# Three of the four indirect transfers of a group wait for VectorE's work on the next tile

### What does this kernel compute?

```python
k = v = mean_4x4(kv) @ w_sr
x = softmax(q @ k.T / sqrt(C)) @ v
for layer in (1, 2):
    e = argmax(x @ w_gate)                       # one expert per token
    y = relu(x @ w1[e]) @ w2[e]
    x = gate[e] * y                              # layer 2 also times sigmoid(x @ w_output_gate)[e]
```

### What does the change do?

Only layer 1's transfers (r.n == 2, those to y_bucket) are changed. Transfer 2 waits for the third h_lo of tile 2gc + 5 in place of the second up-projection. Transfers 1 and 3 get waits of their own, for the first and the fourth h_lo of that tile, each with one increment of scatter_go. Transfer 0 and the transfers of attention (r.n == 1) stay as they were.

```diff
+                elif r.n == 1:
+                    wait(pool, up_done, i - NIT, HP * UNROLL, HP * (2 * gc + 5) + 2)
                 else:
-                    wait(pool, up_done, i - NIT if r.n == 1 else i, HP * UNROLL, HP * (2 * gc + 5) + 2)
+
+                    wait(pool, h_lo_done, i, HP * UNROLL, HP * (2 * gc + 5) + 3)
                 wait(pool, r.halved, i, 4, 2 * gc + h + 1)
                 pool.sem_inc(r.scatter_go, 1)
                 for s in range(h * SUB, (h + 1) * SUB):
+                    if r.n == 2 and s % SUB:
+
+                        wait(pool, h_lo_done, i, HP * UNROLL, HP * (2 * gc + 5) + 1 + 3 * h)
+                        pool.sem_inc(r.scatter_go, 1)
                     nc.gpsimd.indirect_dma_start(
```

### What did one profiled run look like?

One profiled execution on the slowest core, in us unless ns is written; L12 is line 12 of the kernel. 1 busy time (PEld: TensorE's weight loads), 2 busy tenths in 40 slices (PEclk: granted clock), 3 DMA queues, 4 the chain that ended last, 5 costly groups with the idle time before them and its releaser, 6 DMA issues. The chain is left out here.

```text
span 1846.5 us, 53440 instructions
## 1 busy us (share of the span) xinstructions
PE 1820.1 (99%) x15316; PEld 1799.0 (97%) x15316; DVE 1358.5 (74%) x3535; ACT 1195.0 (65%) x2533; POOL 856.0 (46%) x1019
## 2 busy tenths in 40 slices
PE   8999999999999999999999999999999999999998
PEld 7999999999999999999999999999999999999998
DVE  7778888888888787777878778876555555555555
ACT  4777777777777665666656666655666666666664
POOL 6467764477775443444434444334333333333333
PEclk9999999999999999999999999999999999999999
DMA  8245442145542432222262222262211116251111
GB/s 332 103 152 191 168 150 77 56 152 190 174 168 101 133 69 64 53 54 57 57 182 53 54 57 56 52 188 50 68 46 46 46 46 178 67 156 46 46 46 35
DMA packets 246844, 185.49 MB, mean 100 GB/s; under 512 B 177429, under 2 KB 204180, under 8 KB 243168
## 3 DMA queue, kind: packets, MB, share of 16 engines
q1 hardware_dynamic: 221440, 133.74, 25.7%
q0 software_dynamic: 25312, 50.64, 7.3%
HBM read 71.79 MB, written 87.59 MB: 86 GB/s over the span
## 5 line engine op out<-in xcount | busy, mean ns | idle before, releaser
L1790 DVE SCALAR_TENSOR_TENSOR h_lo<-psum,h_hi 128x512 fp32r<-128x512 f32 x800 | 548.4, 688 | 316.9 <-ACT h_hi L1578 311.5
L1578 ACT ACTIVATE h_hi<-psum 128x512 fp32r<-128x512 f32 x800 | 476.2, 596 | 420.9 <-PE psum L1365 418.8
L1071 POOL DMA_INDIRECT out<-rows x200 | 196.4, 982 | 366.6 <-DVE rows L1811 328.4
L435 POOL DMA_INDIRECT y_bucket<-kv_store,place x200 | 197.3, 986 | 355.0 <-DVE place L388 301.2
L1365 PE MATMUL psum<-x_hi,w_split 128*128 128x256 f32 x1600 | 333.7, 285 | 4.8 <-DVEq L1871 2.2
L1365 PE MATMUL psum<-x_hi,w 128*128 128x256 f32 x1600 | 332.4, 283 | 1.9 <-DMA w<-w_table 1.2
L1382 PE MATMUL psum<-h_hi,w 128*128 128x256 f32 x1600 | 305.9, 277 | 0.0
L435 POOL DMA_INDIRECT x_bucket<-rows,place x192 | 190.7, 993 | 233.6 <-DVE place L388 153.5
L1365 PEld LDWEIGHTS psum<-x_hi,w_split 128*128 128x128 f32 x1600 | 265.8, 189 | 5.8 <-issue 4.8
L1365 PEld LDWEIGHTS psum<-x_hi,w 128*128 128x128 f32 x1600 | 263.9, 188 | 2.5 <-DMA w<-w_table 1.4
L1382 PEld LDWEIGHTS psum<-h_hi,w 128*128 128x128 f32 x1600 | 256.6, 188 | 0.0
(11 more groups left out here) (181 smaller groups left out, 4385.5 us busy)
## 6 DMA issues: line engine op xcount, KB each, us to landing
w_table<-w_split SPq DMA_DIRECT2D x64, 512.0 KB, 4.0
w_raw<-in_moe_w SPq DMA_DIRECT2D x64, 256.0 KB, 4.5
kv_store<-in_kv SPq DMA_DIRECT2D x24, 512.0 KB, 10.8
q_in<-in_q SPq DMA_DIRECT2D x48, 256.0 KB, 2.8
w<-w_table SPq DMA_DIRECT2D x12, 1024.0 KB, 6.8
w_split<-w_table SPq DMA_DIRECT2D x8, 1024.0 KB, 6.2
kv_hi<-w_table SPq DMA_DIRECT2D x5, 1024.0 KB
y_bucket<-kv_store,place POOLq DMA_INDIRECT x200, 2.6
```

Source lines behind the costliest of these rows:

```text
L435: nc.gpsimd.indirect_dma_start(r.bucket[:, :], bass.IndirectOffsetOnAxis(r.place[:, g, s:s + 1], 0), r.rows[:, g, s, :], None, bounds_chec ...
L1071: nc.gpsimd.indirect_dma_start(out[:, :], bass.IndirectOffsetOnAxis(rows[:, g, s, ID:ID + 1], 0), rows[:, g, s, 0:D].bitcast(F32), None, b ...
L1578: nc.scalar.activation(h_hi[:, p, :], bank[p][:, :], ACT.Relu).then_inc(h_hi_done, 1)
L1790: nc.vector.scalar_tensor_tensor(h_lo[:, p, :], bank[p][:, :], 0.0, h_hi[:, p, :].bitcast(F32), ALU.max, ALU.subtract).then_inc(h_lo_done, 1)
```

### How long did it take before?

| what | value |
|---|---|
| median of three runs | 1844.49 us (1843.98 to 1847.72) |
| profiled execution | 1848.29 us, span 1846.5 us |
| TensorE (PE) busy | 1820.1 us, 99% |
| VectorE (DVE) busy | 1358.5 us, 74% |
| ScalarE (ACT) busy | 1195.0 us, 65% |
| GpSimd (POOL) busy | 856.0 us, 46% |
| y_bucket transfers (L435) | 200, 986 ns each, 197.3 us |
| granted TensorE clock | 0.998 of full |

### What did the forecast say?

Layer 1 was taken as bound by TensorE, busy 592.81 of 600 us. No work is removed and later transfers were to land in time, so 0 us, up to 1 us either way: 1844.8 us, 8 in 10 between 1842 and 1848.5.

### What happened to the run time?

New time over old: 1.0028, so close to no change.

The changed kernel took 1852.23 us (median of 16 runs, 1848.19 to 1856.22), the kernel before 1846.67 us in the runs beside it. The ratio is 1.0028, with a 95% interval of 1.0019 to 1.0037: slower by about 5.2 us (0.0028 of 1846.67).

What follows compares the result with a forecast made beforehand.

Steps and rivals of the forecast that it cites:

- At most 7.2 us is there to win in layer 1, so TensorE sets the pace.: Layer 1, 690 to 1290 us: TensorE is busy 592.81 of 600 us, leaving at most 7.2 us to win.
- Of TensorE's idle time only the 1.7 us on onehot can descend from a transfer.: Layer 1: only 1.7 us on onehot can come from transfers; VectorE stood 11.0 us, five times, before overwriting rows.
- The second transfer moves by 0.1 to 0.3 us, since its h_lo is done before it would start.: GpSimd's second transfer: its h_lo is done at 1004.11, before the start at 1004.43, so it moves 0.1 to 0.3 us.
- The fourth transfer moves by some 1.4 us, and the third by about as much.: GpSimd's fourth transfer waits for the h_lo ending at 1008.01, starting some 1.4 us later; the third moves about as much.
- The second lands 2.6 us after its start, 0.7 us before it must.: Second transfer: at a median of 2.6 us it lands at 1007.3, before VectorE writes behind the h_lo ending at 1008.01.
- The third and fourth have time enough.: Last two transfers of a group: they have until one tile later, about 5.9 us, and would land near 1011.2.
- As the strongest way to slower, VectorE's five waits could become fifteen, 1850 us.: Late-landing transfers start later still; VectorE's five waits become fifteen, giving 1850 us; slower by over 0.2% has chance 0.11.
- No contention between GpSimd and VectorE to win back.: VectorE's h_lo takes 0.69 us both beside the fourth transfer and in its place at 1003.42, so nothing to win.
- Up to 1 us either way from how transfers meet weight loads.: Path to the end: 0 us change, with up to 1 us either way from how transfers meet weight loads.

### Why was the prediction wrong?

The prediction was 1844.8 us, no change against the 1844.49 us known then, with a chance of 0.11 for slower by over 0.2%. The changed kernel took 1852.23 us. The kernel before took 1846.67 us in the runs beside it, so 2.2 us of the distance is the base. The rest is the change: 1.0028 times the kernel before (1.0019 to 1.0037), about 5.2 us slower. The main cause is two waits of VectorE for transfers to land that stand ahead of TensorE, each worth about half of the loss:

- **At the hand-over from layer 1 to layer 2.** With the new waits only in the last group before the hand-over, the kernel took 1848.96 us (ratio 1.0018, about 3.3 us). VectorE must see that group's last transfers landed before it releases layer 2's first tile. In the trace of the whole change the fourth transfer started at 1255.64 instead of 1251.46 us; against the start of the last h_lo ahead of the hand-over (1251.70 before, near 1253.4 after) it went from 0.2 us ahead to some 2.2 us behind. TensorE's gap grew from 2.23 to 4.16 us, and the time lost to a lower clock behind it from 1.7 to 2.7 us (worked out below): 2.9 us in all.
- **In groups that meet a weight load.** With the new waits in all groups but that last one it took 1849.75 us (1.0017, about 3.1 us), and with the second transfer's wait alone 1849.09 us (1.0013, about 2.4 us). In the trace one such wait, near 1212 us, grew from none to 4.33 us on VectorE, and TensorE was busy 2.35 us less from 1210 to 1250 us. From the first transfer of that group to the first of the last group before the hand-over it is 38.4 us before and 41.6 us after: 2.3 us more in the group of the stall and 0.9 us in the ones behind it. Not every weight load does this: near 926 to 943 us, where weights are loaded too, VectorE waited 7.1 us for landings before and 5.9 us after.

Step by step:

- *At most 7.2 us is there to win in layer 1, so TensorE sets the pace.* Right: from 790 to 890 and from 990 to 1190 us it was never idle, before or after.
- *Of TensorE's idle time only the 1.7 us on onehot can descend from a transfer.* This is the step that failed first. The list of waits had a 2.2 us wait of TensorE for a semaphore instruction of VectorE, and the row names only the last link. One link behind it, in VectorE's code for the skipped tiles, stands a wait for the landing of exactly the transfers that the change delays. With that wait moved behind the release, the changed kernel took 1845.66 us and the kernel before 1843.41 us: the hand-over had cost about 2.0 us before the change (0.2 to 3.9) and 4.4 us after it (1.5 to 7.3).
- *The second transfer moves by 0.1 to 0.3 us, since its h_lo is done before it would start.* It moved by more: it starts at 1209.33, where the first one's end and the usual 0.30 us give 1208.78 (1207.49 + 0.99 + 0.30), so 0.55 us late. The h_lo had ended at 1208.45; from there to the start it was 0.88 us.
- *The fourth transfer moves by some 1.4 us, and the third by about as much.* Mis-sized: counted from the first transfer of the group, both moved by some 2.3 us (near 1208 us the third went from 2.60 to 4.89 us, the fourth from 3.89 to 6.17 us). The prediction held the fourth only to its own h_lo. It also follows the third, which starts 0.96 us after the end of the h_lo that it waits for, and 1.29 us later the fourth can start.
- *The second lands 2.6 us after its start, 0.7 us before it must.* The median hides the groups that matter. Beside a 1 MB weight load issued 0.41 us behind it, it was not seen landed until 7.3 us after its start; 0.98 us ahead of the load it had landed within 3.5 us. The eight traces divide in this way: in the four with the second transfer 0.40 to 0.41 us ahead of the load VectorE stood 3.45 to 4.33 us, in the four with 0.97 to 0.98 us it did not stand at all. Of the Trainium skill, "DMA: Bandwidth & Descriptors", in its section on queues, rings and completion order, says that each DMA engine takes turns between the queues that have work for it, one packet at a time. The trace is in line with it as far as it goes, with landing times of 2.5 us at the median and up to 8.9 us; no row shows the packets, so why half a microsecond decides is not shown.
- *The third and fourth have time enough.* Right for all groups but the last as long as the second is not late: with the second transfer left free and these two delayed, TensorE was busy 38.75 of 40 us from 1210 to 1250 us, as before the change (38.57), and the kernel took 1849.92 us (1.0018), the same as with only the last group changed. In the one group where the second is late they add 0.8 to 0.9 us.
- *As the strongest way to slower, VectorE's five waits could become fifteen, 1850 us.* The direction and nearly the size were right, with the wrong count: 5 waits of 11.0 us became 6 of 16.9 us in layer 1. That is at most the half of the loss that lies ahead of the hand-over; that the time came out near is luck.
- *No contention between GpSimd and VectorE to win back.* Right for what it looked at: h_lo took 688 ns at the mean before and after. But there was contention with GpSimd's copies of halves (the last part has the rows): VectorE's row copies took 28.7 us before and 15.7 us after. It won nothing, as VectorE does not set the pace.
- *Up to 1 us either way from how transfers meet weight loads.* Too small: one meeting cost 2.3 us. Early in layer 1 the second transfer's wait also gained: one group took 13.03 instead of 14.39 us, and the four traces with that wait (12.65 to 13.03 us) do not overlap with the four without it (13.81 to 14.57 us). In the trace of the whole change this gain of 1.4 us stands against 3.2 us lost behind the weight load and 2.8 us lost at the hand-over; the whole spans differ by 4.7 us (1846.5 and 1851.2 us).

What remains open: the two halves measured apart add to 6.4 us where 5.2 us was measured together, which the intervals allow. The second transfer's wait alone cost the group of the stall 1.4 us of the 2.3 us in its one trace, of an execution (1844.16 us) that was faster than the kernel before; its timed loss was 2.4 us with an interval from 0.4 to 4.4 us. Why the early gain comes is not shown.

### What carries over to other kernels?

When a transfer is delayed, list every wait for its landing, in the boundary code too (skips, hand-overs, last iterations), and follow each wait of the bottleneck engine one link further than its row names. A slack worked out from the median landing time holds for quiet stretches only: look at the groups that run beside the large loads, and at how far ahead of the load the transfer is issued (here 0.4 or 1.0 us, at one load). When one of several transfers is held back, the ones behind it move with it. A wait that guards an overwrite belongs directly in front of the overwrite, not in front of the release of other work.

### What was not expected of the hardware?

A wait for an h_lo that had already ended still held GpSimd back: it stood 0.85 us ahead of its second transfer instead of 0.30 us, although the h_lo had ended at 1208.45 us, ahead of the 1208.78 us at which the transfer would have started. From the end of the h_lo to the start of the transfer it was 0.88 us here, 0.96 us for the third transfer of this group, and 1.13 us for the second transfer of a group near 1002 us. No run tells how this splits between the semaphore and GpSimd's own wait.

VectorE's copy of two integers per partition ahead of the row product takes longer when GpSimd copies at the same time. In the kernel before, GpSimd's copy of halves starts at 1213.77 us, and the row copy at 1213.70 takes 0.75 us; in the changed kernel GpSimd's copy comes at 1214.64 us, and the row copy at 1216.67 takes 0.17 us. Of the row copies of the kernel before, the 29 that overlap with one of GpSimd's took 0.62 us at the mean, the others 0.16 us; no run changes this alone. All row copies of the stretch, before and then after (busy us, mean ns, idle before them):

```profile
L1809 DVE COPY kv_store<-tags 128x2 int32<-128x2 int32 x94 | 28.7, 305 | 11.9 <-DMA y_bucket<-kv_store,place 11.0 <-issue 0.7
```

```profile
L1816 DVE COPY kv_store<-tags 128x2 int32<-128x2 int32 x94 | 15.7, 167 | 22.3 <-DMA y_bucket<-kv_store,place 16.9 <-issue 5.4
```

After a gap TensorE's granted clock can fall to half, 1.2 GHz, for some microseconds. These are stretches of 2 us of the kernel before, where the gap was 2.23 us and ended at 1254.61 (the granted clock is the third number from the right, 1.00 is 2.4 GHz):

```profile
1254.00:1256.00 2.00, 1.39 (x11) 1.42 (x12) 0.36 (x2) 0.41 (x1) 1.16 (x2) 0.95 0.00 0
1256.00:1258.00 2.00, 2.00 (x11) 2.00 (x11) 0.69 (x1) 1.02 (x3) 0.00 (x0) 0.50 0.00 0
1258.00:1260.00 2.00, 2.00 (x16) 1.96 (x15) 0.59 (x3) 1.20 (x5) 0.00 (x0) 0.69 0.00 0
```

And of the changed kernel, where the gap was 4.16 us and ended at 1258.30:

```profile
1258.00:1260.00 2.00, 1.70 (x8) 1.73 (x9) 0.36 (x2) 0.05 (x1) 1.17 (x2) 0.50 0.00 0
1260.00:1262.00 2.00, 2.00 (x11) 2.00 (x11) 0.69 (x1) 1.22 (x2) 0.00 (x0) 0.50 0.00 0
1262.00:1264.00 2.00, 2.00 (x13) 2.00 (x12) 0.34 (x2) 0.68 (x3) 0.00 (x0) 0.56 0.00 0
```

Counted as busy time times the missing clock, that is 1.7 us lost before (1.39 x 0.05 + 2 x 0.50 + 2 x 0.31) and 2.7 us after (1.70 x 0.50 + 2 x 0.50 + 2 x 0.44). With the new waits in all groups but the last, a gap of 2.38 us was followed by the drop as well. With the second transfer's wait alone, a gap of 2.21 us was followed by a clock of 1.00 throughout, so the short gap costs this only in some executions; all three traces with a gap of 3.9 to 4.2 us had the drop. The Trainium skill, "TensorE: Matmul & The Clock Gate", in its part on the clock gate, says that the granted clock has two levels, 1.2 GHz after idleness and 2.4 GHz when busy. The trace agrees: the rows are at 0.50 and 1.00, or between where a stretch holds both.
